# Attention output of a one-head unit taken over 65 columns of [V | 1 | V] instead of 129 of [V V | 1]

## The edit

V of a pair of heads is stored as 64 columns of V, a column of ones, and 64 columns of V again (one unused column pads the pair to 130). A one-head unit multiplies by the 65 columns that hold its own V and the ones; the unit of two heads still takes all 129. The reciprocal reads PSUM column 64 instead of 128. V comes in four transfers for a pair and batch instead of two, in runs of 256 bytes instead of 512. The memsets of the ones, the zeros and the 1e-9 follow the new layout.

```diff
-        vals = place("v_and_one", [P, FULL + 1, H // 2, 2 * D + 1])
+        vals = place("v_one_v", [P, FULL + 1, H // 2, 2 * (D + 1)])
...
             def load_v(b, j):
-                sp.dma_start(vals[:, 0:FULL, j, 0:2 * D],
-                             v[b][j, 0:FULL * P, :].rearrange("(c p) d -> p c d", p=P)).then_inc(v_in[j], DMA)
-                sp.dma_start(vals[0:REST, FULL, j, 0:2 * D], v[b][j, FULL * P:S, :]).then_inc(v_in[j], DMA)
+                for e in (0, 1):
+                    to, of = slice(e * (D + 1), e * (D + 1) + D), slice(e * D, e * D + D)
+                    sp.dma_start(vals[:, 0:FULL, j, to], v[b][j, 0:FULL * P, of].rearrange("(c p) d -> p c d", p=P)
+                                 ).then_inc(v_in[j], DMA)
+                    sp.dma_start(vals[0:REST, FULL, j, to], v[b][j, FULL * P:S, of]).then_inc(v_in[j], DMA)
...
                     if v_unit < H:
-                        rhs = vals[0:k, c, v_unit // 2, :]
+                        cols = slice(v_unit % 2 * D, v_unit % 2 * D + D + 1)
+                        rhs = vals[0:k, c, v_unit // 2, cols]
                     else:
-                        rhs = vals[0:k, c, bass.ds(rd.pair_before, 1), :].rearrange("p a n -> p (a n)")
-                    mm = pe.matmul(ps[:, B_OUT, 0:2 * D + 1], pt[0:k, c, :], rhs, start=(c == 0), stop=(c == FULL))
+                        cols = slice(0, 2 * D + 1)
+                        rhs = vals[0:k, c, bass.ds(rd.pair_before, 1), cols].rearrange("p a n -> p (a n)")
+                    mm = pe.matmul(ps[:, B_OUT, cols], pt[0:k, c, :], rhs, start=(c == 0), stop=(c == FULL))
...
-                            col, to = D * (unit % 2), x[:, unit * D:(unit + 1) * D]
+                            col, to = (D + 1) * (unit % 2), x[:, unit * D:(unit + 1) * D]
...
-                            nc.scalar.activation(x[:, TAIL_AT:DM], ps[:, B_OUT, 0:2 * D],
-                                                 ACT.Copy, scale=rinv[:, i:i + 1]).then_inc(x_out, 1)
+                            halves = ps[:, B_OUT, 0:2 * (D + 1)].rearrange("p (e n) -> p e n", e=2)
+                            nc.scalar.activation(x[:, TAIL_AT:DM].rearrange("p (e n) -> p e n", e=2),
+                                                 halves[:, :, 0:D], ACT.Copy, scale=rinv[:, i:i + 1]).then_inc(x_out, 1)
...
-                        nc.vector.reciprocal(rinv[:, k:k + 1], ps[:, B_OUT, 2 * D:2 * D + 1]).then_inc(inverted, 1)
+                        nc.vector.reciprocal(rinv[:, k:k + 1], ps[:, B_OUT, D:D + 1]).then_inc(inverted, 1)
```

More of the change, by code:

```diff
@@ L586, in attend @@
                 if v_unit in (0, 2, 4) and u >= 0:
-                    pe.wait_ge(v_in[v_unit // 2], (rd.batch + 1) * 2 * DMA)
+                    pe.wait_ge(v_in[v_unit // 2], (rd.batch + 1) * 4 * DMA)
                     if v_unit == 4:
-                        pe.wait_ge(v_in[3], (rd.batch + 1) * 2 * DMA)
+                        pe.wait_ge(v_in[3], (rd.batch + 1) * 4 * DMA)
                 pe.wait_ge(turned_copied, t + 1)
@@ L1021, in _ @@
             nc.vector.memset(pt[REST:REST + 1, FULL, :], 1.0).then_inc(ones_set, 1)
-            nc.vector.memset(vals[REST:REST + 1, FULL, :, 0:2 * D], 0.0).then_inc(ones_set, 1)
+            nc.vector.memset(vals[REST:REST + 1, FULL, :, :].rearrange("p j (e n) -> p j e n", e=2)[:, :, :, 0:D], 0.0
+                             ).then_inc(ones_set, 1)
             ve.wait_ge(ones_set, 3)
-            nc.vector.memset(vals[REST:REST + 1, FULL, :, 2 * D:2 * D + 1], EPS).then_inc(ones_set, 1)
+            nc.vector.memset(vals[REST:REST + 1, FULL, :, D:D + 1], EPS).then_inc(ones_set, 1)
             k_low_part(0, 0)
@@ L1135, in _ @@
             nc.gpsimd.memset(ident[:, :], 0.0).then_inc(blank_set, 1)
-            nc.gpsimd.memset(vals[:, :, :, 2 * D:2 * D + 1], 1.0).then_inc(ones_set, 1)
+            nc.gpsimd.memset(vals[:, :, :, D:D + 1], 1.0).then_inc(ones_set, 1)
             po.wait_ge(blank_set, 1)
```

## The computation

```python
scores = (q @ k.transpose(0, 1, 3, 2)) / sqrt(64)          # (4, 8, 576, 576)
kth = np.partition(scores, -32, axis=-1)[..., -32:-31]
scores = np.where(scores >= kth, scores, -1e9)
attn = np.exp(scores - scores.max(-1, keepdims=True))
attn = attn / (attn.sum(-1, keepdims=True) + 1e-9)
x = (attn @ v) laid out as (2304, 512)
h = x @ w_in;  x = (h - tanh(h)) @ w_out                   # 512 -> 2048 -> 512
h = x @ w2_in; out = elu(h) @ w2_out                       # 512 -> 2048 -> 512
```

## Baseline

| | us |
|---|---|
| median of 3 runs (lowest, highest) | 1283.04 (1282.46, 1285.85) |
| span of the profiled execution | 1281.9 |
| PE busy, whole span | 1203.8 (94%) |
| PE weight loads busy | 1039.2 (81%) |
| VectorE (DVE) busy | 896.5 (70%) |
| ScalarE (ACT) busy | 702.2 (55%) |
| GpSimd (POOL) busy | 790.3 (62%) |
| attention output matmuls (L598), 1440 records | 196.1 |
| their weight loads, 1440 records | 183.5 |

### One profiled run, no edit

One profiled execution on the slowest core, in us unless ns is written; L12 is line 12 of the kernel. 1 busy time (PEld: TensorE's weight loads), 2 busy tenths in 40 slices (PEclk: granted clock), 3 DMA queues, 4 the chain that ended last, 5 costly groups with the idle time before them and its releaser, 6 DMA issues.

```text
span 1281.9 us, 23141 instructions
## 1 busy us (share of the span) xinstructions
PE 1203.8 (94%) x6784; PEld 1039.2 (81%) x6784; DVE 896.5 (70%) x1870; ACT 702.2 (55%) x1534; POOL 790.3 (62%) x579
## 2 busy tenths in 40 slices
PE   3678999999998999999999999999999999999997
PEld 2667887888887888888888888788888888888887
DVE  7999999999999999999999995015532222222221
ACT  5667777766776766777766765345432222222221
POOL 4898888888987888988888986332222222222221
PEclk9679999999999999999999999999999999999999
DMA  6410022000022100022000000504001001010000
GB/s 201 168 56 13 20 62 75 30 21 22 23 68 64 32 21 21 25 66 68 28 26 13 21 11 12 188 12 170 1 1 66 1 1 65 0 50 1 1 33 17
DMA packets 46420, 56.81 MB, mean 44 GB/s; under 512 B 13296, under 2 KB 28656, under 8 KB 45808
## 3 DMA queue, kind: packets, MB, share of 16 engines
q1 hardware_dynamic: 46320, 55.59, 13.7%
HBM read 45.61 MB, written 9.96 MB: 43 GB/s over the span
## 4 chain that ended last, share of the span: by engine, by line
PE 71%; issue 12%; DVE 6%; ACT 5%; POOL 4%; DVEq 0%; DMA 0%; ACTq 0%; POOLq 0%; SPq 0%
PE ps L683 15%; PE ps L728 15%; PE ps L611 11%; PE ps L626 10%; PE ps L598 9%; PE ps L579 4%; PE ps L563 2%; PE ps L564 2%; PE ps L653 2%; DVE best L973 1%; POOL keep L1104 1%; DVE work L1005 1%; DVE best L964 1%; PE ps L580 1%; ACT kT_hi_over_lo L755 1%
## 5 line engine op out<-in xcount | busy, mean ns | idle before, releaser
L1104 POOL TENSOR_SCALAR keep<-scores,best 128x576 f32<-128x576 f32 x144 | 253.6, 1761 | 58.3 <-DVE best L964 55.9
L1148 POOL TENSOR_TENSOR elu_lo<-elu_h,elu_hi 128x512 fp32r<-128x512 f32 x72 | 92.9, 1290 | 305.7 <-ACT elu_hi L755 305.7
L598 PEld LDWEIGHTS ps<-v_and_one,weights_T 128*128 128x128 f32 (+1 forms) x1440 | 183.5, 198 | 56.0 <-issue 49.3
L598 PE MATMUL ps<-v_and_one,weights_T 128*128 128x129 f32 (+2 forms) x1440 | 196.1, 285 | 34.9 <-ACT x L865 33.0
L1110 POOL TENSOR_TENSOR kept_weights<-work,keep 128x576 f32<-128x576 f32 x144 | 205.9, 1430 | 26.8 <-POOL keep L1104 17.8
L964 DVE MAX8 best<-work 128x8 f32<-128x576 f32 x288 | 213.8, 742 | 0.2
L1043 DVE TENSOR_SCALAR exp_h<-exp_h 128x512 f32<-128x512 f32 x72 | 30.7, 427 | 239.9 <-ACT exp_h L907 239.9
L755 ACT ACTIVATE weights_T<-ps 128x512 f32<-128x512 f32 (+1 forms) x288 | 115.1, 433 | 118.6 <-PE ps L580 105.1
L907 ACT ACTIVATE exp_h<-ps 128x512 f32<-128x512 f32 x72 | 43.1, 598 | 194.3 <-PE ps L683 194.3
L821 ACT ACTIVATE work<-scores,exp_bias 128x576 f32<-128x576 f32 x144 | 111.6, 775 | 24.4 <-DVE best L964 24.0
L563 PE MATMUL ps<-kT_hi_over_lo,qT_hi 128*128 128x288 f32 (+1 forms) x320 | 106.1, 347 | 20.1 <-DVE kT_hi_over_lo L937 15.5
(11 more groups left out here) (83 smaller groups left out, 2880.7 us busy)
## 6 DMA issues: line engine op xcount, KB each, us to landing
kT_raw<-kT SPq DMA_DIRECT2D x64, 144.0 KB, 2.8
w_in_raw<-w_in SPq DMA_DIRECT2D x8, 1024.0 KB, 7.5
w_out_raw<-w_out SPq DMA_DIRECT2D x8, 1024.0 KB, 5.5
qT_raw<-qT SPq DMA_DIRECT2D x64, 96.0 KB, 2.5
ffn_rows<-act SPq DMA_DIRECT2D x18, 256.0 KB, 2.1
v_and_one<-v SPq DMA_DIRECT2D x16, 256.0 KB, 2.7
rows<-ffn_rows SPq DMA_DIRECT2D x4, 1024.0 KB, 6.5
out<-out_rows SPq DMA_DIRECT2D x16, 256.0 KB, 2.4
```

What stands on the lines that cost most here:

```text
L598: mm = pe.matmul(ps[:, B_OUT, 0:2 * D + 1], pt[0:k, c, :], rhs, start=(c == 0), stop=(c == FULL))
L1104: nc.gpsimd.tensor_scalar(keep[:, :], sc[:, i, :], best[:, i, TOP - 1:TOP], None, ALU.is_ge).then_inc(kept, 1)
```

## Timing with the edit

New time over old: 0.9982, so close to no change.

| | before | after |
|---|---|---|
| median of 12 runs, us (lowest to highest) | 1283.96 (1281.99 to 1285.85) | 1281.60 (1280.20 to 1284.55) |
| span of the profiled execution, us | 1281.9 | 1282.2 |
| attention output matmuls, 1440 records, us busy | 196.1 | 191.3 |
| their weight loads, us busy | 183.5 | 186.0 |
| DMA packets | 46420 | 56148 |

The ratio after to before is 0.9982, with a 95% interval of 0.9974 to 0.9989: 2.4 us less, inside the 0.3% that I counted as no change. In a second set of 11 runs the same kernel gave 0.9993 (0.9984 to 1.0002). That is 1.2 us, against the 1283.69 us of the kernel before beside it, and its interval does not exclude zero. The gain is thus some 1 to 2.4 us; two profiled executions of the changed kernel differ by more than that (1282.2 and 1278.2 us).

What follows compares the result with a forecast made beforehand. The prediction took VectorE, not TensorE, to set the pace in the attention part, so nearly all the saving would be lost in waits. 1283 us minus 1 us from the drain gave 1282 us, range 1278 to 1286.

Steps and rivals of the forecast that it cites:

- the 0.3% that I counted as no change: Whole kernel: chance 0.77 of a time within 0.3%, 0.15 of faster by more, 0.08 of slower.
- VectorE sets the pace, and TensorE does not: Attention part: VectorE busy 99.69 and 98.31 of 100 us in two stretches, waiting for TensorE only three times from 100 to 800 us.
- 94% busy share: TensorE's share of busy time, which the prediction called misleading because TensorE waited 34 times, 19.1 us together, for ScalarE.
- The price of a record: Attention output: 0.111 us, falling to 0.056 if scaled with columns, saving 0.55 us a unit; near zero if weight load is floor.
- The end of the attention part: Last stretch, where VectorE waited 10.3 us for TensorE: some five units give at most 2.8 us; 1 us taken.
- Transfers cost nothing: Added V transfers and short runs: no cost, on queues with DMA share 0.04 to 0.18 and a batch ahead.
- The slower side: TensorE idling into the slow clock and becoming the laggard, or more transfers delaying the first round: 1289 us; slower, chance 0.08.
- the sum: Whole kernel: 1283 us less the 1 us expected from the drain, giving 1282 us.

## Review

### Why the prediction was right

The forecast was 1282 us and no measurable change; 1281.60 us was measured, ratio 0.9982 (0.9974 to 0.9989).

The main cause of the outcome: halving the moving columns saved TensorE 0.05 us a unit (1.11 to 1.06), not the 0.55 that its columns promise, because a record waits for the load of its 128 weight columns. And in the full rounds, those in which no keys of a next batch are prepared, even that falls in front of VectorE, which is busy 45.20 of their 45.2 us. 128 units x 0.05 us are 6.4 us of TensorE time, of which 1 to 2.4 us reach the end.

VectorE sets the pace, and TensorE does not: half right. What a saving on TensorE alone is worth was right, and shown. With the weight columns halved in all five output matmuls, so that half of the query rows get no output, a unit's loads took 0.66 us instead of 1.20, and a full round still 45.2 us; the kernel took 1280.2 us. With VectorE relieved of half the width of three of its passes, the same halving of weight columns shortened the round from 45.2 to 43.4 us and the kernel by 22 us. But in the kernel before, relieving VectorE alone left the full rounds at 45.1 to 45.5 us. TensorE stood there at the same limit, within 1%, and its 94% busy share was less misleading than I made it. In a full round a large saving on either engine alone is lost on the other. The 20 us that relieving VectorE brought came from the first two rounds and from the three around a change of batch, one of which went from 55.3 to 51.4 us.

The price of a record: I gave two ends, 0.056 us if it scales with its columns and 0.111 if the weight load is the floor, and let the forecast rest on neither. The floor is what holds. With 129, 65 and 9 moving columns the loads of a unit all took 1.20 us for ten, 0.112 us apart, and with 64 weight columns 0.058. The Trainium skill, TensorE: Matmul & The Clock Gate, section LDWEIGHTS (loading the stationary operand), prices a load at its columns divided by 1.2, in ns, whatever the number of rows: 107 for 128 columns and 53 for 64. The distances in the traces agree, with 5 ns more in each case, and the loads of 65 rows stand as far apart as those of 128; the records of single loads are longer, 0.19 and 0.14 us. Taken as the least distance between loads, that price would have spoken against the large saving beforehand.

The end of the attention part: right in kind, and not the only place. I took 1 us, at most 2.8, from the last stretch, where VectorE waits for TensorE. Measured from the output of the two-head unit of one round to that of the next, the last round went from 42.6 to 41.9 us (42.7 with the 129 columns put back), so 0.7 us. About 0.6 us more came from each of two rounds that I had not thought of, those in which the first keys of the next batch are split: 46.4 to 45.8 and 46.4 to 45.7 us, and 46.4 with the 129 columns put back. The first round of this kind, near 184 us, shows no clear gain (45.8 us before, 46.0 and 45.7 in two executions of the changed kernel). VectorE is not alone the limit in these. What in them makes TensorE the laggard was not isolated. Together that is about 2 us, between the 1.2 and the 2.4 of the two comparisons. The rounds around a change of batch hide the rest: one of them took 53.4 and 51.7 us in two executions of the changed kernel.

Transfers cost nothing: right. Four transfers a pair in runs of 256 bytes, against two of 512 with the ones stored on the two outer sides, took 1282.53 and 1282.54 us side by side, although the second load of w_in goes out 3.8 us later. A cost under 0.1% is not excluded.

The slower side, a TensorE that idles into the slow clock, did not decide the outcome, but it is not absent. The granted clock of the whole profiled executions, 0.980 before and 0.986 after, says little about it, since it hangs much on the opening: from 30 to 85 us the clock was 0.66 before and 0.89 after. In the round around the second change of batch, from about 373 to 430 us, it was 0.97 before and 0.94 after, and the round took 55.3 and 56.1 us. With VectorE relieved in both it was 1.00 and 0.94, and 51.4 and 54.3 us, so that this one round gave back 2.9 us of what TensorE had saved. Each is one execution, and whether the narrower matmuls bring the slow clock was not tried. TensorE's waits for ScalarE's output hardly moved, 19.1 and 18.2 us.

That 1281.60 lies so near to 1282 is partly luck: the kernel before took 1283.96 us in this comparison and not the 1283.04 that the sum started from, and some of the gain came from rounds that were not in it.

### What to carry to other kernels

Before narrowing a matmul's moving side, look at the distance between its weight loads. Here, where the weights change with every matmul, it stayed at 0.112 us for 128 float32 weight columns, and 65 or 9 moving columns instead of 129 bought only the last record of a sequence, some 0.05 us. And test an engine's pace by relieving the other one, alone and together, and stage by stage. Here both were at least 95% busy in a steady stretch, a saving on either alone was lost there, and only both together shortened the round. A gain of the whole kernel may come from other stages: the 20 us of the relieved VectorE did.

### What the runs showed of the hardware that was not expected

A change of the number of weight columns within one accumulation was dear: with 128 columns in the first and last matmul and 64 in the three between, loads that stood 0.112 and 0.058 us apart had 0.258 us between them at the first change and 0.207 us at the second. The transposes change from 128 to 64 weight columns in every unit without such a gap (their loads start 0.11 us apart), but there the outputs are different parts of PSUM. Whether the gap comes from two sizes summed into the same place was not tried.

A float32 matmul of 65 columns over 64 weight columns repeats every 0.058 us for each of its two records, so the moving side of 65 columns takes no more than that.
